# Layout change of the mixed tokens by VectorE and DRAM, and outputs taken from PSUM by VectorE

**Trace summary.** One profiled execution on the slowest core, in us unless ns is written; L12 is line 12 of the kernel. 1 busy time (PEld: TensorE's weight loads), 2 busy tenths in 40 slices (PEclk: granted clock), 3 DMA queues, 4 the chain that ended last, 5 costly groups with the idle time before them and its releaser, 6 DMA issues.

```text
span 1152.0 us, 32222 instructions
## 1 busy us (share of the span) xinstructions
PE 1137.4 (99%) x13288; PEld 1056.5 (92%) x13288; DVE 900.9 (78%) x1163; ACT 771.3 (67%) x844; POOL 125.8 (11%) x80
## 2 busy tenths in 40 slices
PE   6999999999999999999999999999999999999998
PEld 5899999999999999999999999999999999999997
DVE  8878877779777788777797777977778877779744
ACT  6776776667666667766676666667666766666674
POOL 2110011110111100111101111011111011110111
PEclk9999999999999999999999999999999999999999
DMA  9301111101111011110011110111101111101000
GB/s 251 60 33 40 52 52 52 31 21 52 52 52 52 14 38 52 52 52 22 29 52 52 52 52 14 38 52 52 52 18 34 52 52 52 50 15 38 14 14 29
DMA packets 20495, 52.98 MB, mean 46 GB/s; under 512 B 2338, under 2 KB 11697, under 8 KB 20477
## 3 DMA queue, kind: packets, MB, share of 16 engines
q1 hardware_dynamic: 18373, 50.57, 13.1%
q0 software_dynamic: 1984, 1.87, 1.0%
q10 hardware_dynamic: 120, 0.28, 0.1%
HBM read 39.83 MB, written 12.58 MB: 45 GB/s over the span
## 4 chain that ended last, share of the span: by engine, by line
PE 97%; DVE 1%; ACT 1%; DMA 0%; SPq 0%; issue 0%; DVEq 0%
PE hp L801 46%; PE op L828 35%; PE op L837 16%; PE hp L724 1%; DMA x_in<-in_x 0%; ACT r L382 0%; PE hp L730 0%; DVE g_lo L620 0%; PE op L740 0%; ACT r L386 0%; PE op L746 0%; SPq L198 0%; DVE out_sb L636 0%; ACT xT L360 0%; DVE out_sums L632 0%
## 5 line engine op out<-in xcount | busy, mean ns | idle before, releaser
L828 PE MATMUL op<-wo,g_hi 64*128 64x384 f32 x4096 | 599.2, 357 | 0.3 <-DVE g_lo L620 0.2
L837 PE MATMUL op<-wo,g_lo 64*128 64x192 f32 x4096 | 528.1, 247 | 0.0
L801 PE MATMUL hp<-xT,w_hi 64*128 64x512 f32 x3072 | 485.4, 390 | 2.3 <-DVE xT L588 0.9
L382 ACT ACTIVATE r<-hp 128x1024 f32<-128x1024 f32 x256 | 257.6, 1019 | 329.2 <-PE hp L801 329.2
L837 PEld LDWEIGHTS op<-wo,g_lo 64*128 64x128 f32 x4096 | 406.2, 188 | 4.4
L828 PEld LDWEIGHTS op<-wo,g_hi 64*128 64x128 f32 x4096 | 399.4, 184 | 5.3 <-DVE g_lo L620 0.7
L620 DVE TENSOR_TENSOR g_lo<-r,g_hi 128x1024 fp32r<-128x1024 f32 x256 | 313.1, 1224 | 33.1 <-ACT g_hi L393 25.6
L801 PEld LDWEIGHTS hp<-xT,w_hi 64*128 64x128 f32 x3072 | 289.8, 184 | 48.3 <-issue 1.3
L801 PE MATMUL hp<-xT,w_lo 64*128 64x512 f32 x1536 | 309.1, 391 | 0.0
L386 ACT ACTIVATE r<-r 128x1024 f32<-128x1024 f32 x256 | 271.0, 1059 | 6.1
L548 DVE TENSOR_TENSOR tap<-x_in,w_soft 128x768 f32<-128x768 f32 x186 | 177.5, 954 | 3.2
(11 more groups left out here) (53 smaller groups left out, 273.7 us busy)
## 6 DMA issues: line engine op xcount, KB each, us to landing
x_in<-in_x SPq DMA_DIRECT2D x30, 960.0 KB, 4.9
out<-out_sb SPq DMA_DIRECT2D x31, 384.0 KB, 2.3
w_in<-in_weight_gen SPq DMA_DIRECT2D x32, 112.0 KB, 2.0
wo_raw<-in_moe_w_out SPq DMA_DIRECT2D x4, 384.0 KB, 7.3
wo_sums<-in_moe_w_out POOLq DMA_DIRECT2D x4, 384.0 KB, 6.9
w_raw<-in_moe_w_in SPq DMA_DIRECT2D x4, 256.0 KB, 5.4
x_in<-in_x SPq DMA_DIRECT2D x1, 768.0 KB, 6.0
w_raw<-in_moe_w_in SPq DMA_DIRECT2D x8, 64.0 KB, 5.1
```

What stands on the lines that cost most here:

```text
L382: nc.scalar.activation(r[:, b, :], hp[:, PAIR * b:PAIR * (b + 1), :], ACT.Relu).then_inc(relu_done, 1)
L801: mm = nc.tensor.matmul(hp[:, j, :], w, xt, start=start, stop=stop)
L828: nc.tensor.matmul(op[:, t, 0:2 * D], g_hi[rows[h], g % 2, j, t * P:(t + 1) * P], wo[rows[h], k, :, :].rearrange("p a d -> p (a d)"), star ...
L837: mm = nc.tensor.matmul(op[:, t, 0:D], g_lo[rows[h], g % 2, j, t * P:(t + 1) * P], wo[rows[h], k, 0, :], start=False, stop=(k == FT - 1 an ...
```

**Timings so far.**

| | before |
|---|---|
| median of the runs | 1154.01 us |
| the profiled execution: its time / its span | 1154.27 / 1152.0 us |
| TensorE matmul busy | 1137.4 us, 99% |
| VectorE busy | 900.9 us, 78% |
| ScalarE busy | 771.3 us, 67% |
| GpSimd busy | 125.8 us, 11% |
| mean DMA rate | 46 GB/s |
| add of two 128x768 tiles (L563), mean | 951 ns |

**Reference program.**

```python
w = softmax(weight_gen)                    # over the 7 taps; (4, 4096, 8 heads, 7)
x_pad = concatenate([zeros(6), x], axis=1) # x is (4, 4096, 192)
mixed[b, s, h] = sum_k w[b, s, h, k] * x_pad[b, s + k, h]
hidden = mixed.reshape(16384, 192) @ w_in  # (192, 2048)
g = s * relu(hidden) ** 2 + b
out = g @ w_out                            # (2048, 192), float32
```

**Change tried.** From the fourth step on (step 3, counted from 0) TensorE transposes nothing. VectorE finishes the sum of the taps in `acc`, transposes it in blocks of 32x32, copies the high part and subtracts to get the low part (`parts_of_x`); four DMAs write both parts to a DRAM tensor and three read them back with the columns in the partitions (`bounce`), into one of two buffers. Taps 0 and 1 of a step are computed two steps ahead, taps 2 to 6 one step ahead. VectorE takes the outputs out of PSUM in two operations that scale them and add half sums and bias (`output`); ScalarE's evacuation and GpSimd's two additions are gone. Tokens lie in another order in the partitions of the outputs, which are stored by four DMAs a step. Several tiles now share one piece of SBUF (`scratch`). The first three steps are written out by themselves.

```diff
-        first_taps = sb("first_taps", [P, K, STEP, D])
         wo_sums = sb("wo_sums", [P, GROUP, D])
         scaled_sum = sb("scaled_sum", [P, D])
         acc = sb("acc", [P, STEP, D])
-        attn_a = sb("attn_a", [P, STEP, P])
         attn_b = sb("attn_b", [P, STEP, D2])
-        xT1 = sb("xT1", [P, 2, N], F32R)
-        xT2 = sb("xT2", [P, 2, N], F32R)
-
-
-        r = sb("r", [P, 2, PAIR * N])
+        x_parts = sb("x_parts", [P, 2, BLOCKS, STEP, Q], F32R)
+        xT1s = sb("xT1s", [P, 2, 2, N], F32R)
+        xT2s = sb("xT2s", [P, 2, 2, N], F32R)
+        xT1 = xT1s[:, 0, :, :]
+        xT2 = xT2s[:, 0, :, :]
+        x_bounce = nc.dram_tensor("x_bounce", [2 * D, N], F32, kind="Internal")
...
+        scratch = sb("scratch", [P, 2 * PAIR * N + STEP * (4 * D + P)])
+        first_taps = scratch[:, 0:K * STEP * D].rearrange("p (k t d) -> p k t d", k=K, t=STEP)
+        used = 2 * PAIR * N
+        r = scratch[:, 0:used].rearrange("p (b n) -> p b n", b=2)
+        out_sums = scratch[:, used:used + STEP * 2 * D].rearrange("p (t d) -> p t d", t=STEP)
+        used += STEP * 2 * D
+        out_sb = scratch[:, used:used + STEP * D].rearrange("p (t d) -> p t d", t=STEP)
+        used += STEP * D
+        x_blocks = scratch[:, used:used + STEP * D].rearrange("p (t f i) -> p t f i", t=STEP, i=Q)
+        used += STEP * D
+        attn_a = scratch[:, used:used + STEP * P].rearrange("p (t d) -> p t d", t=STEP)
...
             def store(i):
                 sp.wait_ge(out_ready, i + 1)
-                sp.dma_start(out_rows[:, bass.ds(i * (STEP * row), STEP * row)], out_sb[:, :, :]).then_inc(out_stored, FETCH)
-
-            def store_last():
-                last_rows = out_rows[:, (STEPS - 1) * STEP * row:STEPS * STEP * row].rearrange("p (t d) -> p t d", t=STEP)
-                for n in range(2):
-                    sp.wait_ge(last_output_ready, n + 1)
-                    sp.dma_start(last_rows[:, n * PAIR:(n + 1) * PAIR, :], out_sb[:, n * PAIR:(n + 1) * PAIR, :]).then_inc(last_stored, FETCH)
+                for t in range(STEP):
+                    sp.dma_start(quarter_rows[:, :, bass.ds(i * (STEP * row) + t * row, row)],
+                                 out_sb[t * Q:(t + 1) * Q, :, :]).then_inc(out_stored, FETCH)
+
+            def bounce(n, parity):
+
+
+                sp.wait_ge(x_parts_ready, n - BY_PE + 1)
+                for q in range(P // Q):
+                    sp.dma_start(x_bounce[:, q * P:(q + 1) * P].rearrange("(b j) c -> j b c", j=Q),
+                                 x_parts[q * Q:(q + 1) * Q, :, :, :, :].rearrange("j a f t i -> j (a f) (t i)").bitcast(F32)
+                                 ).then_inc(x_bounced, FETCH)
+                sp.wait_ge(x_bounced, (P // Q) * FETCH * (n - BY_PE + 1))
+                by_part = x_bounce[:, :].rearrange("(a d) c -> d a c", a=2)
+                sp.dma_start(xT1s[:, parity, :, :].bitcast(F32), by_part[0:P, :, :]).then_inc(xT1_loaded[parity], FETCH)
+                for h in range(2):
+                    sp.dma_start(xT2s[h * D2:(h + 1) * D2, parity, :, :].bitcast(F32), by_part[P:D, :, :]).then_inc(xT2_loaded[parity], FETCH)
...
-            def add_sums(i, first=False):
-
-                if first:
-                    pool.wait_ge(bias_ready, 1)
-                pool.wait_ge(out_sums_ready, i + 1)
-                pool.wait_ge(g_lo_ready, (i + 1) * PAIRS + PAIRS - 2)
-                nc.gpsimd.tensor_tensor(out_sums[:, :, 0:D], out_sums[:, :, 0:D], out_sums[:, :, D:2 * D],
-                                        ALU.add).then_inc(out_added, 1)
-                if not first:
-                    pool.wait_ge(out_stored, FETCH * i)
-                pool.wait_ge(out_added, i + 1)
-                nc.gpsimd.tensor_tensor(out_sb[:, :, :], out_sums[:, :, 0:D], bias[:, :].unsqueeze(1).to_broadcast([P, STEP, D]),
-                                        ALU.add).then_inc(out_ready, 1)
-
-            add_sums(0, first=True)
-            with pool.Fori(1, STEPS - 1) as i:
-                add_sums(i)
...
-            def evacuate(i, first):
-
-                act.wait_ge(g_used, NG * (i + 1))
-                if not first:
-                    act.wait_ge(out_ready, i)
-                nc.scalar.activation(out_sums[:, :, :], op[:, :, 0:2 * D], ACT.Copy, scale=s_col[:, 0:1]).then_inc(out_sums_ready, 1)
...
-            def step(i, second=False, last=False):
+            def step(i, second=False, third=False, weights=True, last=False):
                 square(i - 1, PAIRS - 1)
-                if not last:
-                    exp_weights(i + 1)
+                if second:
+                    exp_weights(2)
                 for q in range(PAIRS - 2):
                     relu(i, q)
                     square(i, q)
                     if q % 2 == 0:
                         hi_of_g(i, q)
-                    if q == 1:
-                        evacuate(i - 1, second)
+                    if q % 2 == 1 and third and q < 4:
+                        hi_of_odd_g(q, i)
+                    if q == 4 and weights:
+                        exp_weights(i + 2)
...
                         if halo:
                             dve.wait_ge(x_halo_loaded[1], 2 * FETCH)
                             dve.wait_ge(pool_zeroed, PAIR + B)
+                        elif by_pe or after_pe:
+                            dve.wait_ge(sum_ready, sums_before(i))
                         else:
-                            dve.wait_ge(sum_ready, sums_before(i))
+                            dve.wait_ge(x_blocks_ready, i - BY_PE)
...
+            def parts_of_x(n, first=False):
+                dve.wait_ge(sum_ready, (K - 1) * n)
+                if not first:
+                    dve.wait_ge(x_parts_ready, n - BY_PE)
+                nc.vector.transpose(x_blocks[:, :, :, :].rearrange("p t f i -> p (t f i)"),
+                                    acc[:, :, :].rearrange("p t d -> p (t d)")).then_inc(x_blocks_ready, 1)
+                dve.wait_ge(x_blocks_ready, n - BY_PE + 1)
+                if not first:
+                    dve.wait_ge(x_bounced, (P // Q) * FETCH * (n - BY_PE))
+                by_block = x_blocks[:, :, :, :].rearrange("p t f i -> p f t i")
+                nc.vector.tensor_copy(x_parts[:, 0, :, :, :], by_block).then_inc(x_high_ready, 1)
+                dve.wait_ge(x_high_ready, n - BY_PE + 1)
+                nc.vector.tensor_tensor(x_parts[:, 1, :, :, :], by_block, x_parts[:, 0, :, :, :].bitcast(F32),
+                                        ALU.subtract).then_inc(x_parts_ready, 1)
...
+            def output(i, first=False):
+                dve.wait_ge(g_used, NG * (i + 1))
+                if not first:
+                    dve.wait_ge(out_ready, i)
+                nc.vector.scalar_tensor_tensor(out=out_sums[:, :, 0:D], in0=op[:, :, 0:D], scalar=s_col[:, 0:1],
+                                               in1=bias[:, :].unsqueeze(1).to_broadcast([P, STEP, D]),
+                                               op0=ALU.mult, op1=ALU.add).then_inc(out_part_ready, 1)
+                dve.wait_ge(out_part_ready, i + 1)
+                if not first:
+                    dve.wait_ge(out_stored, STEP * FETCH * i)
+                nc.vector.scalar_tensor_tensor(out=out_sb[:, :, :], in0=op[:, :, D:2 * D], scalar=s_col[:, 0:1],
+                                               in1=out_sums[:, :, 0:D], op0=ALU.mult, op1=ALU.add).then_inc(out_ready, 1)
...
+            def step(i, parity, x_count, weights=True, last=False):
+                split_g(i - 1, PAIRS - 2)
+                split_g(i - 1, PAIRS - 1)
                 if not last:
-                    normalise_weights(i + 1)
-                    taps(i + 1, parity, range(0, 1), x_count)
+                    taps(i + 1, parity, range(2, 5), x_count)
                 split_g(i, 0)
-                if not last:
-                    taps(i + 1, parity, range(1, 2), x_count)
+                output(i - 1)
                 split_g(i, 1)
                 if not last:
-                    taps(i + 1, parity, range(2, 5), x_count)
+                    taps(i + 1, parity, range(5, K), x_count)
+                    parts_of_x(i + 1)
                 split_g(i, 2)
                 split_g(i, 3)
-                if not last:
-                    taps(i + 1, parity, range(5, K), x_count)
+                if weights:
+                    shift_weights(i + 2)
                 split_g(i, 4)
+                if weights:
+                    normalise_weights(i + 2)
                 split_g(i, 5)
+                if weights:
+                    taps(i + 2, 1 - parity, range(0, 2), x_count)
...
+                    if n == 0 and g == 0 and not by_pe:
+                        pe.wait_ge(xT1_loaded[parity], FETCH * xT_loads)
+                    if n == 3 and g == 0 and not by_pe:
+                        pe.wait_ge(xT2_loaded[parity], 2 * FETCH * xT_loads)
+                    if n == 3 and g == 0 and by_pe and not first:
```

(190 more changed lines are left out.)

2 lines of the change are left out of this document (removed).

**Predicted.** The prediction took TensorE, its matmuls without a gap, to bound the kernel: 1154 - 10 (transposes gone) + 31 (stands waiting for VectorE) = 1175 us, range 1161 to 1186, with a chance of 0.82 for slower.

**Effect.** Change in run time: +2.4%.

| | before | after |
|---|---|---|
| median of the runs | 1154.1 us | 1181.51 us (1180.91 to 1182.86) |
| ratio | | 1.0237, 95% interval 1.0221 to 1.0254 |
| the profiled execution: its time / its span | 1154.27 / 1152.0 us | 1182.86 / 1181.1 us |
| TensorE matmul busy | 1137.4 us, 99% | 1136.5 us, 96% |
| VectorE busy | 900.9 us, 78% | 966.9 us, 82% |

What follows compares the result with a forecast made beforehand.

Steps and rivals of the forecast that it cites:

- The saving: TensorE's transposes, 505.49 to 505.83 us in the profile, go away in 29 of 32 steps: at best 10 us saved.
- The price: VectorE's work from the outputs' release to group 1's second split: 14.5 us against 13.45, TensorE stands 1.1 in 28 steps, 31 us.
- VectorE's total still fits in a step: VectorE's whole work per step was claimed to fit; only the stretch after the outputs' release was called too full.
- The round trip through DRAM, and the work taken from ScalarE and GpSimd, count for nothing: The round trip has some 14 us of room, and the work taken off ScalarE and GpSimd was not waited for.

**Why the prediction was right.**

**The main cause.** In the changed kernel TensorE stands once in each of 28 steps, at the low part of the second pair of group 1, because VectorE has too much to do between the moment when it may read the outputs from PSUM and that split. This stretch holds 14.2 to 14.4 us of work, and TensorE leaves 13.2. With the splits of group 1's two pairs put ahead of the block transpose and the two operations behind it, and not one instruction fewer, the kernel took 1148.28 us instead of 1181.51. That is 33.2 us, or 28 times 1.2, and the waits of the steady steps are gone from the profile. A spare addition put into the stretch made each step longer by the 0.60 us that it takes there.

**The saving: transposes gone from TensorE, at best 29 x 0.34 = 10 us.** Right in kind, low in size. The second product that held them took 4.97 us and takes 4.56 now, 0.41 a time, 11.9 us in 29. The distance between two neighbouring starts had missed part of it. The saving is real: with the changed layout and the outputs taken by ScalarE and GpSimd as before, the kernel took 1146.36 us against 1154.2. Its steady steps gained 0.40 us each, 11.4 us in 28, and its opening and end gave back 3.9.

**The price: a stretch of 14.5 us where 13.45 are left, so a stand of 1.1 us in 28 steps, 31 us.** This was the step that decided the direction, and it held. From the last matmul of the outputs to the end of the split the stretch lasted 14.4 us in one step (0.20 of waiting, then 531.65 to 545.87) and 14.6 in the next, and the stand cost 1.13 us in one step and 1.31 in the next, 34 us in all. The two output operations were forecast at 1.02 each and measured 1.02, the block transpose at 0.95 and measured 0.98, the copy at 0.6 and measured 0.56, the subtraction at 0.95 and measured 0.96. Adding plain durations left something out, though. Where an operation doesn't need the one just ahead the two overlap by about 0.1 us, and where it does 0.03 to 0.13 us is lost between them. In the step shown the durations add up to 14.4 us and the stretch took 14.2. That the two effects nearly cancel is luck. The Trainium skill, Vector Engine (DVE) Microarchitecture Reference, section 3.8, says that the transposing front end sustains one element per cycle and lane; the trace fits this, since the block transpose of 128x768 took 0.98 us beside 0.95 for an addition of the same size, though no run here gives the engine's cycle.

**VectorE's total still fits in a step.** Right, and shown by the spare addition of 0.69 us put into each of the 28 steps. Inside the stretch it cost 17.5 us (28 times 0.61 is 17.1); in the idle part of the step, nothing (1181.43 us).

**The round trip through DRAM, and the work taken from ScalarE and GpSimd, count for nothing.** Right for the steady steps. No wait of TensorE in the profile is for the transfers, though the DMA rate went from 46 to 90 GB/s, and the kernel with the splits moved forward, in which the parts start through DRAM about 3 us later, ran its steps without a stand, with 11.9 us from the parts being ready to TensorE's start on them. ScalarE's freed 3.4 us a step bought nothing: a step takes 34.88 us in that kernel and as much in the one where ScalarE takes the outputs.

**What made the forecast 6.5 us low.** It counted the steady steps alone. By the profiles they cost 22.8 us, against the 21 forecast. Two misses partly cancel in them, which is luck: the stands cost 34 us instead of 31, and the saving was nearly 2 us larger than forecast.

The opening, in which steps 1 and 2 have orders of their own, cost 5.4 us more than before and was given nothing. TensorE stands in it for 0.36 and 1.84 us at low parts and for 1.10 us at a relu of ScalarE. The longest has the same reason as those of the steady steps: in step 2 the block transpose, the copy and the subtraction also come ahead of group 1's second pair. About 1.4 of the 5.4 us aren't the program's: behind the longest stand the granted TensorE clock was at its lower level for some 3.4 us. The kernel with a spare addition in VectorE's idle time has the same opening and kept its clock in its profile, and there the opening is 133.02 us long instead of 134.40.

The end cost 0.9 us, where the last outputs are stored. All three sum to 29.1 us in the profiled execution, which was the slowest of four by 1 us. Without the fall of the clock they make 27.7, and the medians differ by 27.4.

**The two halves don't add up.** Outputs by VectorE alone: 1155.58 us, 1.4 us more than before. Layout alone: 1146.36 us, 7.8 less. Both: 1181.51 us, 27.4 more. Each half fits into the stretch, with 0.5 us left for the outputs alone and 0.7 to 0.8 for the layout alone; together they overrun it by 1.0 to 1.2 us, and each microsecond over counts 28 times.

**What to carry to other kernels.**

When work is moved to an engine with idle time, look for the stretch that begins where that engine is released by the bottleneck and ends where the bottleneck needs its result. Sum the durations in between, in program order, against the time that the bottleneck leaves; the engine's share of busy time (here 82%) says nothing about it. If the stretch is too long, first move what is needed later behind the result that is waited for: here that one reordering turned 2.4% slower into 0.5% faster. What is moved back has a deadline of its own, here the way through DRAM, which has to be summed in the same way. Two changes that each fit into the same slack have to be summed before they are made together. And steps that the program writes out by themselves need a sum of their own: here the opening cost about 4 us that the forecast put at nothing.

**What the runs showed of the hardware that was not expected.**

- In the profiled execution the granted TensorE clock fell to its lower level, 1.2 GHz, a little over 1 us after TensorE had gone on behind the 1.84 us stand in step 2, and came back to 2.4 GHz with TensorE at work. The two windows below that hold it have means of 0.59 and 0.55, which makes 3.4 us at the lower level. Windows after (busy us of PE, PEld, DVE, ACT, POOL, then granted clock, DMA share, GB/s):

```profile
110.00:112.00 2.00, 0.91 (x12) 0.92 (x14) 1.97 (x4) 1.44 (x3) 0.00 (x0) 1.00 0.57 107
112.00:114.00 2.00, 2.00 (x22) 2.00 (x20) 1.90 (x5) 1.97 (x3) 0.00 (x0) 0.59 0.99 211
114.00:116.00 2.00, 2.00 (x20) 2.00 (x19) 1.97 (x3) 0.18 (x1) 0.00 (x0) 0.55 0.37 80
116.00:118.00 2.00, 2.00 (x26) 1.78 (x24) 1.91 (x3) 0.00 (x0) 0.00 (x0) 1.00 0.58 216
```

  The same two windows of the kernel with a spare addition in VectorE's idle time, which has the same opening and a stand of 1.8 us there too:

```profile
112.00:114.00 2.00, 2.00 (x34) 2.00 (x32) 1.92 (x4) 1.97 (x3) 0.00 (x0) 1.00 0.99 205
114.00:116.00 2.00, 2.00 (x30) 1.92 (x28) 1.94 (x3) 0.38 (x1) 0.00 (x0) 1.00 0.47 103
```

  VectorE read the outputs of step 2 at 133.02 us there and at 134.40 here, so the fall cost about 1.4 us. The kernel with the splits moved forward kept its clock behind a stand of 1.83 us, and the one with the spare addition inside the stretch lost it behind one of 1.82 (0.62 and 0.53 in these windows). So a stand of 1.8 us doesn't bring the fall each time; what does is open. The stands of 0.9 us in the steady steps never did: in windows of 40 us from 120 to 1160 us the mean is 1.00 throughout.
- The stand isn't the same in each step: 0.89 us idle in one and 0.95 in the next, because VectorE's stretch itself is 0.2 us longer in every other step. Between additions and block transpose, and between that and the copy, there is about 0.1 us more each (504.20 to 505.31 against 540.31 to 541.32). The loop's body holds two steps, and why they differ was not tried.
- An operation of VectorE that waits for the one just ahead starts 0.98 to 0.99 us after it, one that doesn't 0.86 to 0.88 us (additions and products of 128x768, durations 0.95; 535.60 to 538.33 in the timeline).
